# A gated and a squared MLP on one core: matmuls of 128 rows, and as pairs on two arrays of 64 rows

### Which function is being tuned?

```
x = conv7(x)                                  # 192 channels
x = (sigmoid(x @ w_gate) * (x @ w_val)) @ w_out     # 192 -> 1536 -> 192
x = (relu(x @ w_in) ** 2) @ w_out2                  # 192 -> 2048 -> 192
```

### What was edited?

All matmuls use 64 rows. The 192 channels are three groups of 64 (`LOWER`, `UPPER`), and every array is put in memory so that the lower half of the partitions serves one product and the upper half another:

- `into` makes nine pairs of 512 columns. In the gated stage the lower half computes the gate tile and the upper half the value tile; in the squared stage they compute two tiles, 8 apart, so the stage has 8 steps of two tiles (`LAG2` = 2 steps). The moving operands are needed on both halves with groups swapped; `spread_x0` and `spread_x1` make these copies by DMA, from SP's queue.
- `outward` makes five pairs per tile for both MLPs, with stationary weights: the lower and the upper 64 hidden units go to different banks of `acc`, and are added afterwards (`y1_copy`, `y1_add`, `z_copy`, `z_add`). The 64 odd channels of the result have two more parts, on the two halves of the partitions; they are brought together by DMA (`cross_y1`, `cross_z`) and added by GpSimd.
- The final output z now has channels on the partitions. `turn` makes 12 transposes per block on TensorE, in two groups, into banks of `hp`; `turn_copy` takes them to the output tile. Three steps use another pair of banks around that (`pair1`, `pair2`).
- On VectorE three taps of the convolution move from the gated stage into the squared stage (`EARLY` = 4 stay), and y1 is added at step 4.

```diff
-LAG1, LAG2 = 3, 5
+R = 64
+LAG1, LAG2 = 3, 2
 RING = 8
 CHUNK = 768
+CHUNK2 = 512
 STAGES = 4
+TR1, TR2 = 5, 3
...
+        w1 = sb("w1", [P, 6, F1], F32R)
+        w2 = sb("w2", [P, 6, F2 // 2], F32R)
...
+        def inward1(k, c0, n):
+            return ([(w_gate[LOWER[k], c0:c0 + n], 0, R), (w_val[UPPER[k], c0:c0 + n], R, P)], n,
+                    [(0, n, w1[:, 2 * k, c0:c0 + n], w1[:, 2 * k + 1, c0:c0 + n])])
+
+        def inward2(k, c0, n):
+            c1 = F2 // 2 + c0
+            return ([(w_in2[LOWER[k], c0:c0 + n], 0, R), (w_in2[UPPER[k], c1:c1 + n], R, P)], n,
+                    [(0, n, w2[:, 2 * k, c0:c0 + n], w2[:, 2 * k + 1, c0:c0 + n])])
...
+        def pair1(t, prev):
+            return 1 if prev and prev[0] == 2 and t == TR1 + 1 else t % 2
+
+        def pair2(p, prev):
+            return 1 if prev[0] == 2 and p == TR2 + 1 else p % 2
...
+            def spread_x0(j):
+                sp.wait_ge(x0_lo, 2 * j + 1)
+                sp.dma_start(xs0_w[lower, 2:4, :], xs0_w[upper, 0:2, :]).then_inc(x0_swapped, 16)
+                sp.dma_start(xs0_w[upper, 2:4, :], xs0_w[lower, 0:2, :]).then_inc(x0_swapped, 16)
+                sp.wait_ge(x0_lo, 2 * j + 2)
+                for to in (lower, upper):
+                    spread = xs0_w[to, 4:6, :].rearrange("p k (g h s) -> p k g h s", g=B // 2, h=2)
+                    for half, of in enumerate((lower, upper)):
+                        sp.dma_start(spread[:, :, :, half, :], y0_rest_w[of, :, :, :]).then_inc(x0_spread, 16)
+
+            def cross_y1(j):
+                sp.wait_ge(y1_added, 2 * j + 2)
+                sp.dma_start(moved[lower, :], y1_parts[upper, :]).then_inc(y1_crossed, 16)
+
+            def spread_x1(j):
+                sp.wait_ge(x1_lo, j + 1)
+                sp.dma_start(xs1_w[lower, 2:4, :], xs1_w[upper, 0:2, :]).then_inc(x1_spread, 16)
+                sp.dma_start(xs1_w[upper, 2:4, :], xs1_w[lower, 0:2, :]).then_inc(x1_spread, 16)
+                sp.wait_ge(x1_rest_lo, j + 1)
+                sp.dma_start(xs1_w[upper, 4:6, :], xs1_w[lower, 4:6, :]).then_inc(x1_spread, 16)
+
+            def cross_z(j):
+                sp.wait_ge(z_added, 2 * j + 2)
+                sp.dma_start(z_moved[lower, :, :], z_blocks[upper, :, 0, :]).then_inc(z_crossed, 16)
+                sp.dma_start(z_moved[upper, :, :], z_blocks[lower, :, 1, :]).then_inc(z_crossed, 16)
+
+            def store(j):
+                sp.wait_ge(turn_copied, 8 * j + 8)
+                sp.dma_start(out_v[bass.ds(j * P, P), :, :], o_sb).then_inc(o_room, 16)
...
+            def add_y1_rest(j):
+                pool.wait_ge(y1_crossed, 16 * (j + 1))
+                nc.gpsimd.tensor_tensor(y1_parts[lower, :], y1_parts[lower, :], moved[lower, :], ALU.add) \
+                    .then_inc(y1_rest_done, 1)
+
+            def low_of_x1_rest(j):
+                pool.wait_ge(x1_hi, 2 * j + 2)
+                nc.gpsimd.tensor_tensor(xs1[lower, 5, :], y1_parts[lower, :], xs1[lower, 4, :].bitcast(F32), ALU.subtract) \
+                    .then_inc(x1_rest_lo, 1)
+
+            def add_z_rest(j):
+                pool.wait_ge(z_crossed, 32 * (j + 1))
+                for half, of in enumerate((lower, upper)):
+                    v = z_blocks[of, :, half, :]
+                    nc.gpsimd.tensor_tensor(v, v, z_moved[of, :, :], ALU.add) \
+                        .then_inc(z_rest_done, 1)
...
-            def into(dst, w, xs, t, ready):
-
-                c = columns(t)
-                pe.matmul(dst, w[:, 0, c], xs[:, 0, :], start=True, stop=False)
-                pe.matmul(dst, w[:, 1, c], xs[:, 0, :], start=False, stop=False)
-                pe.matmul(dst, w[:, 0, c], xs[:, 2, :], start=False, stop=False)
-                pe.matmul(dst, w[:, 2, c], xs[:, 1, :], start=False, stop=False)
-                pe.matmul(dst, w[:, 3, c], xs[:, 1, :], start=False, stop=True).then_inc(ready, 1)
+            def into(pair, w, xs, c):
+
+                for k in range(3):
+                    for wk, xk in ((2 * k, 2 * k), (2 * k + 1, 2 * k), (2 * k, 2 * k + 1)):
+                        s, e = (k, wk, xk) == (0, 0, 0), (k, xk) == (2, 5)
+                        low = pe.matmul(hp[:, 2 * pair, :], w[lower, wk, c], xs[lower, xk, :], start=s, stop=e)
+                        up = pe.matmul(hp[:, 2 * pair + 1, :], w[upper, wk, c], xs[upper, xk, :], start=s, stop=e)
+                return low, up
...
+            def in2(j, p, prev):
+                if p == 0:
+                    pe.wait_ge(x1_spread, 48 * j + 48)
+                turns = prev[0] == 2
+                if p < 2 and not turns:
+                    pe.wait_ge(prod_done, T1 * prev[1] + T1 - 1 + p)
+                elif turns and p in (TR2 + 1, TR2 + 2):
+                    pe.wait_ge(relu_done, T2 * j + 2 * p)
+                elif turns and p == TR2 + 3:
+                    pe.wait_ge(turn_copied, 8 * prev[1] + 8)
                 else:
-                    pe.wait_ge(relu_done, T2 * j + t - 3)
-                into(hp[:, t % 4, :], wi, xs1, t, hid_ready)
+                    pe.wait_ge(relu_done, T2 * j + 2 * p - 2)
+                low, up = into(pair2(p, prev), w2, xs1, columns(p))
+                low.then_inc(hid_ready, 1)
+                up.then_inc(hid_ready, 1)
...
+            def outward(wo, col, slot, first, last, main_room, rest_room):
+
+                h, l = hi[:, slot, :], lo[:, slot, :]
+                hi_w, lo_w, rest_w = wo[:, col, 0:P], wo[:, col, P:2 * P], wo[:, col, 2 * P:2 * D]
+                if first and main_room:
+                    pe.wait_ge(*main_room)
+                for w, v, s, e in ((hi_w, h, first, False), (lo_w, h, False, False), (hi_w, l, False, last)):
+                    pe.matmul(acc[:, 0, :], w[lower], v[lower], start=s, stop=e)
+                    pe.matmul(acc[:, 2, :], w[upper], v[upper], start=s, stop=e)
+                if first and rest_room:
+                    pe.wait_ge(*rest_room)
+                for v, s, e in ((h, first, False), (l, False, last)):
+                    pe.matmul(acc[:, 1, :], rest_w[lower], v[lower], start=s, stop=e)
+                    mm = pe.matmul(acc[:, 3, :], rest_w[upper], v[upper], start=s, stop=e)
+                return mm
...
-                for b in range(B):
-                    h, l, s, e = hi[:, t % RING, columns(b)], lo[:, t % RING, columns(b)], t == 0, t == T2 - 1
-                    both, first = acc[:, b, 0:2 * D], acc[:, b, 0:D]
-                    if not e:
-                        pe.matmul(both, h, wo2[:, t, :], start=s, stop=False)
-                        mm = pe.matmul(first, l, wo2[:, t, 0:D], start=False, stop=False)
-                    else:
-                        pe.matmul(first, l, wo2[:, t, 0:D], start=False, stop=False)
-                        mm = pe.matmul(both, h, wo2[:, t, :], start=False, stop=True)
-                mm.then_inc(out2_done, 1)
...
+            def turn(j, k, pair, free=None):
+
+                a, b = hp[:, 2 * pair, :], hp[:, 2 * pair + 1, :]
+                if free:
+                    pe.wait_ge(*free)
+                if k == 0:
+                    pe.wait_ge(z_rest_done, 2 * j + 2)
+                pe.sem_inc(turn_begun, 1)
+                for n in range(2):
+                    tok, to = columns(2 * k + n), slice(n * R, (n + 1) * R)
+                    pe.transpose(a[:, to], z[lower, tok], ident[lower, lower])
+                    pe.transpose(b[:, to], z[upper, tok], ident[upper, upper])
+                pe.transpose(a[:, P:D], z_blocks[lower, k, 0, :], ident[lower, lower])
+                pe.transpose(b[:, P:D], z_blocks[upper, k, 1, :], ident[upper, upper]).then_inc(turned, 1)
...
+                    if prev and prev[0] == 2 and t == TR1:
+                        turn(prev[1], 0, 0, (prod_done, T1 * j + t))
+                    if prev and prev[0] == 2 and t == TR1 + 1:
+                        turn(prev[1], 1, 0, (turn_copied, 8 * prev[1] + 4))
...
-                for t in range(T2):
-                    in2(j, t, prev)
-                    if rest_:
+                for p in range(T2P):
+                    in2(j, p, prev)
+                    for _ in range(min(2, len(rest_))):
                         o, pj, pt = rest_.pop(0)
                         o(pj, pt)
-                    if t >= LAG2:
-                        out2(j, t - LAG2, prev)
-
-
-            pe.wait_ge(heads, 5)
+                    if p >= LAG2:
+                        for t in (2 * (p - LAG2), 2 * (p - LAG2) + 1):
+                            out2(j, t, prev)
+                    if prev[0] == 2 and p == TR2:
+                        turn(prev[1], 0, 0, (relu_done, T2 * j + 2 * p))
+                    if prev[0] == 2 and p == TR2 + 1:
+                        turn(prev[1], 1, 0, (turn_copied, 8 * prev[1] + 4))
...
+            def turn_copy(j, k, pair):
+                act.wait_ge(turned, 2 * j + k + 1)
+                if k == 0:
+                    act.wait_ge(o_room, 16 * (j + 1))
```

(98 more changed lines are left out.)

235 lines of the change are left out of this document (124 added, 111 removed).

### What did one profiled run look like?

How to read it: one execution, slowest core, us unless ns; L and a number is a source line. 1 busy time by engine, 2 the same in 40 slices (tenths; PEclk the granted TensorE clock), 3 DMA queues, 4 the chain that set the end, 5 groups by cost and what they waited for, 6 DMA issues and landing times.

```text
span 2544.7 us, 36369 instructions
## 1 busy us (share of the span) xinstructions
PE 2511.6 (99%) x12420; PEld 2154.6 (85%) x12420; DVE 1830.9 (72%) x3618; ACT 1168.7 (46%) x2106; POOL 1.6 (0%) x9
## 2 busy tenths in 40 slices
PE   6999999999999999999999999999999999999999
PEld 4788888888888888888888888888888888888888
DVE  8877677776777776777767777677777677776745
ACT  3544444344444444444444434444444444444444
POOL 0000000000000000000000000000000000000000
PEclk9999999999999999999999999999999999999999
DMA  3100000000000000000000000000000000000000
GB/s 112 40 13 12 0 12 12 12 12 6 6 12 12 12 10 3 12 12 12 12 0 12 12 12 12 6 6 12 12 12 10 2 12 12 12 12 0 7 7 13
DMA packets 39653, 33.44 MB, mean 13 GB/s; under 512 B 1488, under 2 KB 37840, under 8 KB 39632
## 3 DMA queue, kind: packets, MB, share of 16 engines
q1 hardware_dynamic: 39616, 33.17, 4.3%
q10 hardware_dynamic: 16, 0.00, 0.0%
HBM read 20.58 MB, written 12.58 MB: 13 GB/s over the span
## 4 chain that ended last, share of the span: by engine, by line
PE 97%; DVE 2%; issue 0%; DMA 0%; ACT 0%; DVEq 0%; SPq 0%
PE acc L342 15%; PE hp L283 12%; PE hp L284 11%; PE hp L287 11%; PE hp L285 11%; PE hp L286 11%; PE acc L343 7%; PE acc L329 4%; PE acc L325 3%; PE acc L328 3%; PE acc L326 3%; PE acc L327 3%; PE acc L346 1%; DVE xT L594 1%; PE acc L345 0%
## 5 line engine op out<-in xcount | busy, mean ns | idle before, releaser
L567 DVE TENSOR_TENSOR lo<-hid_t,hi 128x512 fp32r<-128x512 f32 x896 | 612.4, 684 | 0.3
L556 DVE TENSOR_TENSOR hid_t<-act_t 128x512 f32<-128x512 f32 x512 | 353.8, 691 | 345.6 <-ACT act_t L443 343.5
L440 ACT ACTIVATE act_t<-hp 128x512 f32<-128x512 f32 x384 | 229.7, 598 | 751.9 <-PE hp L287 751.5
L342 PE MATMUL acc<-wo,hi 128*128 128x384 f32 x1920 | 573.5, 356 | 0.0
L443 ACT ACTIVATE act_t<-hp 128x512 f32<-128x512 f32 x512 | 305.8, 597 | 437.9 <-PE hp L287 436.4
L343 PE MATMUL acc<-wo,lo 128*128 128x192 f32 x1920 | 483.4, 252 | 0.0
L551 DVE TENSOR_TENSOR hid_t<-hp,act_t 128x512 f32<-128x512 f32 x384 | 265.2, 691 | 241.2 <-PE hp L287 236.6
L343 PEld LDWEIGHTS acc<-wo,lo 128*128 128x128 f32 x1920 | 366.3, 191 | 18.7
L342 PEld LDWEIGHTS acc<-wo,hi 128*128 128x128 f32 x1920 | 361.9, 188 | 17.9
L429 ACT CAST hi<-hid_t 128x512 fp32r<-128x512 f32 x512 | 314.9, 615 | 44.4 <-DVE hid_t L556 41.0
L594 DVE STREAM_TRANSPOSE xT<-xin 32x128 f32<-32x128 f32 (+1 forms) x1024 | 275.6, 269 | 31.3
(11 more groups left out here) (79 smaller groups left out, 3741.9 us busy)
## 6 DMA issues: line engine op xcount, KB each, us to landing
xin<-in_x_dram SPq DMA_DIRECT2D x32, 384.0 KB, 3.3
out_dram<-stage SPq DMA_DIRECT2D x32, 384.0 KB, 2.6
stage<-in_moe_w_out_dram SPq DMA_DIRECT2D x7, 384.0 KB, 3.3
stage<-in_moe_w_gate_dram SPq DMA_DIRECT2D x2, 384.0 KB, 4.6
stage<-in_moe_w_gate_dram SPq DMA_DIRECT2D x4, 192.0 KB, 4.3
stage<-in_moe_w_val_dram SPq DMA_DIRECT2D x2, 384.0 KB, 5.3
stage<-in_moe_w_val_dram SPq DMA_DIRECT2D x4, 192.0 KB, 5.3
stage<-in_moe_w_in_dram SPq DMA_DIRECT2D x2, 384.0 KB, 5.2
```

The lines of the kernel that those rows point to most:

```text
L342: pe.matmul(both, h, wo2[:, t, :], start=s, stop=False)
L556: dve.tensor_tensor(hid_t[:, t % 4, :], act_t[:, t % 2, :], act_t[:, t % 2, :], ALU.mult).then_inc(sq_done, 1)
L567: dve.tensor_tensor(lo[:, t % RING, :], hid_t[:, t % 4, :], hi[:, t % RING, :].bitcast(F32), ALU.subtract).then_inc(done, 1)
```

### What were the times without the change?

| what | value |
|---|---|
| median of 3 runs | 2546.76 us (2546.69 to 2546.76) |
| profiled execution, its span | 2544.7 us |
| PE busy | 2511.6 us, 12420 matmuls |
| DVE busy | 1830.9 us |
| ACT busy | 1168.7 us |
| chain that ended last | PE 97%, DVE 2% |
| DMA | 33.44 MB, mean 13 GB/s |

### Did it help?

Change in run time: -1.2%.

| | before | after |
|---|---|---|
| median of 4 runs, us | 2546.73 (2546.69 to 2546.76) | 2514.9 (2514.59 to 2515.74) |
| ratio, 95% interval | | 0.9876 [0.9864, 0.9888] |
| profiled span, us | 2544.7 | 2512.9 |
| mean granted clock (1 is 2.4 GHz) | 1.000 | 0.996 |

What follows compares the result with a forecast made beforehand. TensorE's matmuls bound the kernel, busy 2511.6 of 2544.7 us. 2544.7 - 2505.9 + 2375.7 (pairs) + 41 (transposes) + 54 (y1) + 12.7 (ends) = 2522.2 us of span, so 2524 us median, 0.9% faster; range 2400 to 2720.

Steps and rivals of the forecast that it cites:

- The price of a pair: All matmuls: a pair takes one full matmul's distance, 0.232 us; 10240 pairs cost 2375.7 us against 2505.9.
- What must fit are two weight loads per pair ... barely: In each pair, two weight loads take 0.214 to 0.23 us together and just fit into 0.232 us.
- Rival A: Pairs: each weight load adds 0.0187 us, so a pair takes 0.2507 us, +191 us: 2716; chance 0.22.
- Rival B: Pairs: a half's load may not run under that half's matmul, 0.320 us, 3425; without overlap 4900; chance 0.08.
- C: Pairs: the extra above streaming is shared or hidden; half gone 2429, all gone 2333; chance 0.20.
- span model of the Trainium skill: Pairs: about 4 ns per extra tile, so a pair of 0.236 us and a time of 2565.
- Where the passes go: Inputs and squared output: 130.2 us removed, from the squared output's short matmuls with their loads and half a pass per input.
- The turn: Transposes of the final output: 384 at 0.107 us, one behind the other, 41 us; no wait around them.
- The chain of 1.79 us: Step behind a turn: last matmul's start through activation and product takes 1.79 us, under TensorE's 2.03 us of work.
- The wait for y1: First squared output waits 1.8 us for VectorE's sum behind a tap, in 30 squared stages: 54 us, bounds 0 to 108.
- The ends: Start +1.7 us, after the last product +7.5, x1 swap of the last squared stage +3.5; together 12.7 us.
- The zeros: Sum z, VectorE, ScalarE, GpSimd, SP and the swaps by DMA: all hidden, priced at zero.

Runs made afterwards that it cites:

- lone_lower: The changed kernel without eight of the nine upper-half matmuls in every input pair; 2570.97 us, ratio 1.0092 to the kernel before.
- turn_twice: The changed kernel with every transpose made twice, 24 a block for 12; 2515.6 us, ratio 0.9878 to the kernel before.
- tap_later: The changed kernel with one VectorE tap moved from the squared stage's tile 3 to 5, the last from 6 to 7; 2480.92 us, ratio 0.9742.
- tap_y1: As tap_later, with the copies and the sum of y1 one tile earlier, at tile 3; 2454.8 us, ratio 0.964 to the kernel before.

### Why was the prediction right, and where not?

**The price of a pair** held, and with it the sign: 0.2305 us measured, 0.232 taken. The reason given (each half changes its weights behind its own stream) is shown by the loads of after and by lone_lower. One sign was wrong: the upper half's matmuls start with the lower half's, not between them. "What must fit are two weight loads per pair ... barely" was wrong: they run side by side, so that limit isn't there. Rival A is dead by lone_lower. Rival B falls with the loads of after: the rule of the Trainium skill behind it (a load overlaps a matmul only in other row groups) does not hold in this trace, for halves as little as for the full array. C did not come either: the extra above 0.2133 us stays, and what it is was not settled. The 2565 us that the prediction worked out from the span model of the Trainium skill (same page and part) did not come: in the rows above the halves start 0.00 to 0.01 us apart, which could hold the 4 ns, but the distance from pair to pair did not grow by them.

**Where the passes go** was wrong in the words "the short matmuls of the squared output with their own weight loads". The count of pairs was right, but the squared output cost 2.26 us and costs 2.34. All the gain is the tenth pass of 20 inputs a block, 20 x 0.23 = 4.6 us, against 78.31 - 73.76 = 4.55 measured.

**The turn**: 41 us for transposes and no wait was the wrong way round. The chain of 1.79 us was right to 0.01; TensorE's own work (2.03) was too long, because the six transposes take about 0.17 us and not 0.64. A step with a turn takes 0.41 us more, and the restart 0.1: 32 us, with transposes free (turn_twice).

**The wait for y1**: place, releaser and size as forecast, 1.82 us for 1.8, 31 waits for 30; the pair behind each wait added 0.1. 59 for 54 us. tap_later and tap_y1 show the cause.

**The ends.** The start was "+1.7 us" and is +5.6 (first matmul at 30.25 for 24.66): I gave SP one landing and forgot that it issues six transfers one after another, 0.5 to 1.2 us each. Block 1 has the same chain, uncovered, and was left out: +8.2 with its low clock. The last squared stage waits 3.4 us by the starts (3.5), but the low clock behind it, 1.6 us with the restart, was in no step; 11.3 us lie behind the last product (12.1). The sum also kept, without naming it, 2544.7 - 2505.9 - 24.66 - 4.97 = 9.2 us that the kernel before spends beside its blocks: the low clock at the start and waits for the product in the first two blocks. In the kernel after the same places cost 6.5 us by the starts.

| term, us | forecast | measured | difference |
|---|---|---|---|
| 10240 pairs | 2375.7 | 2360.3 | -15.4 |
| turns | 41 | 31.5 | -9.5 |
| y1 | 54 | 59 | +5 |
| start | 1.7 | 5.6 | +3.9 |
| block 1 | 0 | 8.2 | +8.2 |
| end, last x1 swap with its low clock | 11 | 11.8 | +0.8 |
| low clock and waits in the first two blocks | 9.2 | 6.5 | -2.7 |

Together -9.7, so 2522.2 would be 2512.5, against a span of 2512.9. So the mechanism of the large terms held, but that the forecast was off by only 9 us is in part luck: it is the remainder of errors of up to 15 us that cancel.

**The zeros** held: no wait for z, and behind block 1 no swap, no GpSimd and no SP is in a wait until the last squared stage. "Zero for all of these" failed at block 1, by its swap.

### What carries over to other kernels?

Two half-row matmuls on the two halves of the array cost one full matmul's time, weight loads included, if they alternate in the program and nothing between them uses the full array; count passes, not instructions. A saving on the bounding engine brings what stood ahead of its releasers to light: here the order on VectorE took 60 us of the 146 (4.55 us a block) that the passes had given, and moving one tap and one sum gave it back. Read a wait by the distance of starts, since the idle column left out 0.3 us of each.

### What was not expected of the hardware?

- A wait costs more than its idle time: the pair behind it takes 0.33 to 0.34 us instead of 0.23, behind the wait for y1 as behind a turn.
- With the inputs on half of the array, the wait of 1.66 us for y1 was followed by 1.2 GHz in most blocks of lone_lower and not in four; with pairs it never was. Behind the longer waits of after (3.2 us at the last x1 swap, 5.5 us at block 1) pairs too ran at 1.2 GHz for a while.
- VectorE and GpSimd seem to slow each other (read from their coincidence, not tested by a run of its own). In after, VectorE's tap and GpSimd's addition begin together:

```profile
593.63 2.19 DVE L722 SCALAR_TENSOR_TENSOR y<-xT,taps,y 128x512 f32<-128x512 f32 x2
```

```profile
593.58 1.29 POOL L333 TENSOR_TENSOR y_parts<-y_parts,moved 64x512 f32<-64x512 f32 x1 [24.66 <-DMA moved<-y_parts]
```

The two tap instructions take 1.14 us elsewhere. In tap_later, where the tap stands elsewhere, the addition starts (585.54) just behind a square of VectorE (585.43), and GpSimd's addition pays (group of the line: count, then busy us and mean ns, then the idle time before):

```profile
L333 POOL TENSOR_TENSOR y_parts<-y_parts,moved 64x512 f32<-64x512 f32 x32 | 72.5, 2265 | 808.5 <-DMA moved<-y_parts 808.5
```

2.27 us each for the 1.29 of the row above. Both are hidden here and cost no time.
